# A delta-rule recurrence ahead of two MLPs: VectorE turns the merged inverses, with a new order of the first groups

## The diff under test

TensorE's turning products and ScalarE's copies of them go; VectorE turns the merged inverses with one transpose per part (`turned`), behind the merge of each part. ScalarE copies the cross products of part 0 behind `merged_first` and `norm(1)`. The inversion steps that stood between VectorE's state sums of group 0 are gone from there, and the shares at which it does those of group 1 are others. Eleven identity products (5, 3 and 3) are put about the first merges, and six old ones are taken out. Half of `merge_1(1)` moves between the cross products of part 0. The Gram products of group 2 change place and banks. For group 3 the norm steps come one pair later.

```diff
--- before.py
+++ after.py
@@ -147,8 +147,8 @@
             sem(x) for x in ("sq_done", "ss_part", "ss_rdy", "n0_rdy", "n_rdy", "gam_rdy", "tb_zero"))
         xh_rdy, th_rdy, xt_rdy = sem("xh_rdy"), sem("th_rdy"), sem("xt_rdy")
 
-        x16_rdy, t16_rdy, m1_mm, m1_sb, m2_mm, mt_mm = (
-            sem(x) for x in ("x16_rdy", "t16_rdy", "m1_mm", "m1_sb", "m2_mm", "mt_mm"))
+        x16_rdy, t16_rdy, m1_mm, m1_sb, m2_mm = (
+            sem(x) for x in ("x16_rdy", "t16_rdy", "m1_mm", "m1_sb", "m2_mm"))
         xm_rdy, tm_rdy, xtm_rdy = sem("xm_rdy"), sem("tm_rdy"), sem("xtm_rdy")
         vn_rdy, nb_in = sem("vn_rdy"), sem("nb_in")
         kq_mm, mt_raw, mt_sb = sem("kq_mm"), sem("mt_raw"), sem("mt_sb")
@@ -216,6 +216,10 @@
             b = first + 8 * j
             return b, b, b + 1, b + 3, b + 4, b + 6
 
+        def norm_at(g, j):
+
+            return j + 1 if g == 1 else j
+
         def second(q):
 
             return q < GQ and q % 2 == 1
@@ -240,9 +244,6 @@
 
         def merge_bank(k):
             return (hbank[0], ybank[1], Q)[k]
-
-        def turn_bank(k):
-            return (ybank[2], ybank[0], Q)[k]
 
         def merged_or(q, sem_merged, sem_whole):
 
@@ -464,19 +465,6 @@
                     m.then_inc(m2_mm, 1)
                     filled(bank, xm_rdy, k + 1)
 
-            def merge_t(k):
-
-                g, lo, hi = PART[k]
-                bank = turn_bank(k)
-                take(bank)
-                e.wait_ge(xm_rdy, k + 1)
-                for u in range(lo, hi):
-                    for a in quads[::2]:
-                        m = e.matmul(bank[a, QC * u:QC * u + QC], XH[g % 2][a, u, HC:C],
-                                     ident[a, a.start:a.start + QC], start=True, stop=True)
-                m.then_inc(mt_mm, 1)
-                filled(bank, tm_rdy, k + 1)
-
             def first_cross_a(k):
 
                 e.wait_ge(xm_rdy, k + 1)
@@ -668,19 +656,22 @@
                     e.matmul(bank[:, 0:128], ident[:, :], ident[:, :], start=True, stop=True)
 
             e.wait_ge(gram_sb, GB)
+            keep_busy(5, hbank[0])
             merge_1(0)
+            e.wait_ge(gram_sb, GB + 1)
+            keep_busy(3, hbank[1])
             merge_2(0)
+            keep_busy(3, hbank[1])
             first_cross_a(0)
-            merge_t(0)
+            merge_1(1, range(NU // 2, NU // 2 + 8))
             e.wait_ge(mt_raw, GQ)
             first_cross_b(0)
-            merge_1(1)
+            merge_1(1, range(NU // 2 + 8, NU))
             update_product(0)
             update_product(1)
             merge_2(1)
             output_and_state(0)
             output_and_state(1)
-            merge_t(1)
             first_cross_a(1)
             state_product(2)
             transpose_y(0)
@@ -689,22 +680,21 @@
             first_cross_b(1)
             update_product(2)
             update_product(3)
-            take(ybank[1])
             output_and_state(2)
             output_and_state(3)
             gram_to(2 * GB, ybank[0])
-            keep_busy(6, ybank[1])
             transpose_y(2)
             transpose_y(3)
-            gram_to(2 * GB + 1, ybank[1])
+            units_to(1)
+            gram_to(2 * GB + 1, state_banks[0])
             units_to(2)
             merge_1(2, range(0, NU // 2))
             units_to(3)
-            gram_to(2 * GB + 2, state_banks[0])
+            gram_to(2 * GB + 2, state_banks[1])
             units_to(4)
             merge_1(2, range(NU // 2, NU))
             units_to(5)
-            gram_to(2 * GB + 3, state_banks[1])
+            gram_to(2 * GB + 3, state_banks[0])
             units_to(6)
             merge_2(2, range(0, NU // 2))
             units_to(8)
@@ -712,7 +702,6 @@
             units_to(9)
             e.wait_ge(gram_sb, 3 * GB)
             cross_a(GQ, True)
-            merge_t(2)
             units_to(10)
             cross_b(GQ)
             for g in range(1, NG):
@@ -798,13 +787,6 @@
                     m = e.activation(XH[g % 2][a:a + HC, lo:hi, 0:HC], XH[g % 2][a:a + HC, lo:hi, HC:C], ACT.Copy)
                 m.then_inc(xtm_rdy, 1)
 
-            def merged_t(k):
-                g, lo, hi = PART[k]
-                e.wait_ge(mt_mm, k + 1)
-                for a in (0, 64):
-                    m = e.activation(TH[a:a + HC, lo:hi, 0:QC], columns(turn_bank(k), k)[a:a + HC], ACT.Copy)
-                m.then_inc(tm_rdy, 1)
-
             def first_cross_a(k):
                 e.wait_ge(f_mm, 2 * k + 2)
                 for a in (0, 64):
@@ -916,10 +898,9 @@
             masked_raw(2, PR[:, 1, :])
             masked_raw(3, Q)
             merged_x(0)
-            first_cross_a(0)
-            merged_t(0)
             merged_first(0)
             norm(1)
+            first_cross_a(0)
             first_cross_b(0)
             split_w(0)
             update_out(0)
@@ -927,12 +908,11 @@
             merged_x(1)
             split_w(1)
             output(0)
-            merged_t(1)
+            merged_first(1)
             output(1)
             first_cross_a(1)
             split_w(2)
             transposed(0)
-            merged_first(1)
             transposed(1)
             first_cross_b(1)
             update_out(2)
@@ -943,18 +923,18 @@
             transposed(3)
             norm(2)
             gram_out(2 * GB, ybank[0])
-            gram_out(2 * GB + 1, ybank[1])
+            units_to(2)
+            gram_out(2 * GB + 1, state_banks[0])
             units_to(3)
-            gram_out(2 * GB + 2, state_banks[0])
+            gram_out(2 * GB + 2, state_banks[1])
             units_to(5)
-            gram_out(2 * GB + 3, state_banks[1])
+            gram_out(2 * GB + 3, state_banks[0])
             units_to(8)
             merged_x(2)
             units_to(9)
             cross_a(GQ)
-            merged_t(2)
+            merged_first(2)
             units_to(10)
-            merged_first(2)
             cross_b(GQ)
             for g in range(1, NG):
                 for j in range(GQ):
@@ -973,7 +953,7 @@
                         cross_b(q + 1)
                     units_to(tr - 1)
                     transposed(q)
-                    if g + 2 < NG and j == 1:
+                    if g + 2 < NG and j == norm_at(g, 1):
                         norm(g + 2)
             units_to(2 * NF * (NG - 1) - 1)
 
@@ -1071,6 +1051,12 @@
                                        half[:, 1:1 + QC].unsqueeze(1).to_broadcast([128, hi - lo, QC]),
                                        ALU.mult, ALU.add).then_inc(m1_sb, 1)
 
+            def turned(k):
+
+                g, lo, hi = PART[k]
+                e.wait_ge(xm_rdy, k + 1)
+                e.transpose(TH[:, lo:hi, :], XH[g % 2][:, lo:hi, HC:C]).then_inc(tm_rdy, 1)
+
             def whole_step(g, n):
 
 
@@ -1226,10 +1212,10 @@
                         def fill(more):
                             if F >= NF:
                                 fill_at(phase_of(at[0]) + more / 8, 18)
-                            elif more == 1 and 5 <= at[0] < LEAD:
+                            elif more == 1 and at[0] in (5, 9, 11):
                                 fill_share(2, 1.0, 28)
-                            elif more == 1 and at[0] > LEAD:
-                                fill_at(phase_of(at[0]) + 0.2, 8)
+                            elif more == 1 and at[0] > LEAD and (at[0] - LEAD) % 10 not in (1, 7):
+                                fill_at(phase_of(at[0]) + 0.2, 10)
                         gate(F, fill)
                     at[0] += 1
 
@@ -1253,25 +1239,27 @@
             norm_half(1, 0)
             norm_half(1, 1)
             norm_root(1)
+            turned(0)
             fill_share(1, 0.01)
             norm(1)
+            fill_share(1, 0.22)
             merge_1(1)
+            fill_share(1, 0.36)
+            turned(1)
             for r in (0, 1):
-                fill_share(1, 0.20 + 0.03 * r)
                 state(r)
             for r in (0, 1):
-                fill_share(1, 0.28 + 0.08 * r)
+                fill_share(1, 0.40 + 0.08 * r)
                 state_product(2 + r)
-                fill_share(1, 0.32 + 0.08 * r)
+                fill_share(1, 0.44 + 0.08 * r)
                 transposed(r)
             norm_half(2, 0)
-            fill_share(1, 0.50)
+            fill_share(1, 0.70)
             norm_half(2, 1)
             norm_root(2)
+            fill_share(1, 0.79)
             for r in (0, 1):
-                fill_share(1, 0.62 + 0.03 * r)
                 state(2 + r)
-            fill_share(1, 0.77)
             for r in (0, 1):
                 transposed(2 + r)
             fill_share(1, 0.85)
@@ -1280,6 +1268,8 @@
             finish(1)
             units_to(3)
             merge_1(2)
+            units_to(8)
+            turned(2)
             for g in range(1, NG):
                 ahead = g + 2 < NG
                 for j in range(GQ):
@@ -1292,18 +1282,18 @@
                     units_to(kq - 1)
                     masked(q)
```

(14 more changed lines are left out.)

## The computation

```python
def _attn_ref(q, k, v, beta):            # B, H, S, D = 4, 8, 768, 48
    k_n = k / (np.linalg.norm(k, axis=-1, keepdims=True) + 1e-06)
    state = np.zeros((B, H, D, D), dtype=np.float32)
    for t in range(S):
        y[:, :, t] = np.einsum('bhd,bhde->bhe', q[:, :, t], state)
        v_old = np.einsum('bhde,bhd->bhe', state, k_n[:, :, t])
        state = state + beta_t * np.einsum('bhd,bhe->bhde', k_n[:, :, t], v[:, :, t] - v_old)
    return y

h = x @ w_in                             # x: 3072 x 384, w_in: 384 x 2048
g = np.where(h >= 1, h, np.where(h <= -1, 0.0, (h + 1) ** 2 / 4))
x = g @ w_out                            # first MLP
h = x @ w_in2
g = h * np.clip(h + 3.0, 0.0, 6.0) / 6.0
out = g @ w_out2                         # second MLP
```

## The kernel as it stood

| | |
|---|---|
| time, median of 3 runs | 1076.08 us (1076.0 to 1077.55) |
| the profiled execution's own time | 1068.62 us |
| its span | 1066.8 us |
| PE busy | 1024.6 us, 96% |
| DVE busy | 632.0 us, 59% |
| ACT busy | 480.6 us, 45% |
| POOL busy | 109.0 us, 10% |

### One profiled run, no edit

How to read it: one execution, slowest core, us unless ns; L and a number is a source line. 1 busy time by engine, 2 the same in 40 slices (tenths; PEclk the granted TensorE clock), 3 DMA queues, 4 the chain that set the end, 5 groups by cost and what they waited for, 6 DMA issues and landing times.

```text
span 1066.8 us, 26448 instructions
## 1 busy us (share of the span) xinstructions
PE 1024.6 (96%) x11772; PEld 836.5 (78%) x11772; DVE 632.0 (59%) x1179; ACT 480.6 (45%) x913; POOL 109.0 (10%) x86
## 2 busy tenths in 40 slices
PE   6789989999999999999999999999999999999997
PEld 6777767777777777877788788888888888888886
DVE  7565888688767765876443465654444445454443
ACT  6537646455555554444544575423323233232322
POOL 0512323110000000000000152300000000000000
PEclk8559989999999999999999999999999999999999
DMA  8157456755565555665654586100000000000000
GB/s 316 50 170 248 161 180 213 253 169 173 175 197 179 155 159 164 177 194 156 171 167 135 173 297 197 30 1 30 1 1 30 1 30 1 0 30 1 30 1 30
DMA packets 44050, 129.19 MB, mean 121 GB/s; under 512 B 5408, under 2 KB 6048, under 8 KB 43936
## 3 DMA queue, kind: packets, MB, share of 16 engines
q1 hardware_dynamic: 43936, 127.49, 37.8%
HBM read 110.17 MB, written 17.30 MB: 119 GB/s over the span
## 4 chain that ended last, share of the span: by engine, by line
PE 88%; DVE 6%; ACT 3%; issue 2%; DMA 0%; SPq 0%; ACTq 0%; DVEq 0%
PE ybank L1496 7%; PE ybank L1491 7%; PE ybank L1492 7%; PE ybank L624 5%; PE HB L609 5%; PE HB L611 5%; PE HB L610 5%; PE ybank L625 4%; PE ybank L629 4%; PE HB L1478 4%; PE HB L1477 4%; PE HB L1476 4%; PE Q L556 2%; PE Q L1478 2%; PE Q L1477 2%
## 5 line engine op out<-in xcount | busy, mean ns | idle before, releaser
L1570 DVE SCALAR_TENSOR_TENSOR gf<-ua,ub 128x512 f32<-128x512 f32 x96 | 66.5, 692 | 196.0 <-ACT ub L1529 196.0
L624 PE MATMUL ybank<-ghi,wpair 128*128 128x512 f32 x240 | 102.1, 426 | 7.6 <-DVE ghi L1213 5.3
L609 PE MATMUL HB<-xhi,wpair 128*128 128x512 f32 x240 | 98.5, 410 | 0.4 <-DVE xlo L1203 0.4
L625 PE MATMUL ybank<-ghi,wpair 128*128 128x512 f32 x240 | 95.1, 396 | 0.0
L610 PE MATMUL HB<-xlo,wpair 128*128 128x512 f32 x240 | 93.9, 391 | 0.0
L611 PE MATMUL HB<-xhi,wpair 128*128 128x512 f32 x240 | 93.8, 391 | 0.0
L1210 DVE TENSOR_TENSOR gf<-ua,HB 128x512 f32<-128x512 f32 x80 | 54.5, 682 | 65.1 <-ACT ua L879 64.5
L1528 ACT ACTIVATE ua<-HB 128x512 f32<-128x512 f32 x48 | 28.8, 600 | 141.3 <-PE HB L1478 141.3
L877 ACT ACTIVATE ua<-HB 128x512 f32<-128x512 f32 x80 | 47.8, 597 | 92.2 <-PE HB L611 91.9
L1575 DVE TENSOR_TENSOR glo<-gf,ghi 128x512 fp32r<-128x512 f32 x112 | 86.8, 775 | 3.9
L1491 PE MATMUL ybank<-ghi,w2hi 128*128 128x512 f32 x216 | 84.1, 389 | 0.0
(11 more groups left out here) (237 smaller groups left out, 2305.5 us busy)
## 6 DMA issues: line engine op xcount, KB each, us to landing
wpair<-wsplit SPq DMA_DIRECT2D x160, 384.0 KB, 3.2
kc<-chain_in SPq DMA_DIRECT2D x24, 896.0 KB, 6.2
wraw<-w_mlp SPq DMA_DIRECT2D x32, 384.0 KB, 4.9
wsplit<-wpair SPq DMA_DIRECT2D x16, 768.0 KB, 6.8
kblk<-k_block SPq DMA_DIRECT2D x6, 768.0 KB, 6.7
out_t<-x SPq DMA_DIRECT2D x6, 768.0 KB, 3.3
kg<-gram_in SPq DMA_DIRECT2D x16, 256.0 KB, 3.2
x<-gram_in SPq DMA_DIRECT2D x2, 768.0 KB, 6.1
```

The source lines that it names most:

```text
L609: e.matmul(hbank[F % 2][:, :], wh[:, 0, c], xhi[x][:, k, :], start=k == 0, stop=False)
L624: e.matmul(ybank[k][:, :], wh[:, 1, c], ghi[F % 2][:, :], start=f == 0, stop=False)
L625: e.matmul(ybank[k][:, :], wl[:, 1, c], ghi[F % 2][:, :], start=False, stop=False)
L1570: e.scalar_tensor_tensor(gi[:, :], ua[i][:, :], 6.0, ub[i][:, :], ALU.min, ALU.mult)\
```

## Measured

The edit saved 1.1% of the run time.

The changed kernel takes 1062.83 us (median of 4 executions, 1062.53 to 1063.08) against 1076.82 us before (1076.0 to 1077.72): 14.0 us less, ratio 0.9885, 95% interval 0.9857 to 0.9913 (12.4 us by the ratio). The changed kernel has only these four executions; against the medians of 1072.41 to 1075.88 us that the kernel before had later, beside the experiments, the 14.0 us would be 9.6 to 13.1. The profiled execution of before took 1068.62 us, 8 us less than its timed ones, so these two traces show only 6 us of the 14.

What follows compares the result with a forecast made beforehand. TensorE's own instructions, not only waits, were taken to bound the low-clock stretch before the MLPs' full pace, near 89 us. Gains from removed products, clock and state sums, less a delay, summed to about 9 us: 1067 us, range 1059 to 1073.

Steps and rivals of the forecast that it cites:

- The term for these products: Group 1's turning products, 2.4 us on TensorE between MLP units: removing them was counted as 1.5 us gained.
- The products of group 0: Turning products in the slow stretch before the MLPs' full pace, 4.0 us on TensorE: removing them counted as 3 us gained.
- VectorE's transposes: VectorE's turning in TensorE's place: estimated at 1.05 us for each half of group 0 and 2.1 us for group 1.
- The clock about the first merges: Eleven identity products keep TensorE active in 28 to 32 us; a higher clock counted as 3 us, at most 8.5 in 40 to 60.
- Six old products: Six old identity products removed from TensorE, 1.6 us of its time: counted as 1.5 us gained.
- The state sums: Earlier state sums were to take 1 to 2 us from TensorE's 3.1 us wait near 140 us.
- A delay by VectorE's turn of group 1: VectorE's turn of group 1 may delay a gate of the MLP and give 1 us back.

## Review

### Why the prediction was right in its direction, and where its sum failed

The prediction gave 1067 us with a range of 1059 to 1073 and 0.88 for faster; the kernel takes 1062.83 us. It rested on a sum of about 9 us, against 14.0 measured, so the direction and the range were right and the terms partly were not.

**The main cause.** About half of the gain is the turning of the merged inverses on VectorE. Alone, in the kernel before, it took the time from 1075.88 to 1068.25 us, 7.6 us of the 14.0 (6.0 of 12.4 by the ratios), and most of that comes from group 1, whose 64 small products TensorE did between two units of the MLP: with these alone taken over by VectorE the kernel took 1068.63 us beside 1074.21. With the same 64 products put back on TensorE and read by nobody it took 1073.20 us, so it is their standing there that costs, 4.6 us by the medians, and not ScalarE's copies. Most of the rest lies ahead of the first gate (VectorE's first operation on a hidden block of the MLP): beside a trace of the kernel before at 1076.07 us the changed kernel is 7.9 us ahead there, loses 2.3 us of it by the fourth gate, and gains 6.1 us from the fourth gate to the seventh, where the products of group 1 stood. In that first stretch the turn, the eleven identity products and the new order act together.

**The term for these products was mis-sized.** The prediction took 2.4 us from the row of the products and counted 1.5 us for them. That row came from an execution of 1068.62 us, in which they ran without a break. A second trace of the kernel before, of 1076.07 us, has a wait of 2.40 us in their middle and a low granted clock from 116.4 to 123.3 us; it falls 5.6 us behind the first trace between the fourth and the sixth gate and ends 7.5 us behind it. The prediction had seen both numbers, 1068.62 in the profile and 1076.08 timed, and did not ask what the profile lacked. Nine large products of the same TensorE time in their place cost 1.6 us beside the 4.6 us of the small ones; the ranges of the two kernels overlap, so that the number of instructions is the cause is likely and not shown. A low clock behind such a wait is seen in one trace, and the profiled execution with the unread products had the low stretch without one; how often either comes in the timed executions stays open.

**The products of group 0** were counted at 3 us. The turn of all parts gained 7.6 us and that of group 1 alone 5.6, which leaves about 2, within the doubt of 2 to 3 us between kernels that did not run side by side. VectorE's transposes were estimated at 1.05 and 2.1 us and took 0.71 and 1.24.

**The clock about the first merges**, counted at 3 us, was right in part. The eleven identity products cost 4.0 us of TensorE's busy time, against the 2.9 counted. In 28 to 32 us TensorE was busy for 2.09 of 4 us before, at a mean clock of 0.88, and 3.88 us after, at 1.00; the low stretch that follows went from 44.4 us (31.0 to 75.4) to 37.6 us (33.0 to 70.6). The Trainium skill, page "TensorE: Matmul & The Clock Gate", section "What's actually happening", says that the default state is throttled and activity releases it; the trace agrees in this stretch, where 0.88 became 1.00, and shows less of it behind: from 40 to 60 us before, TensorE was busy for 17.10 of 20 us and stayed at 0.50. And the products pay only in company: added to the kernel before they moved the median by 2.75 us with an interval that includes no change (ratio 0.9964 to 1.0014), with the low stretch still 44.3 us long and the first gate 1.4 us later; beside VectorE's turn they shortened it to 37.5 us, and the kernel took 1065.95 us; taken out of the changed kernel they cost 8.2 us (1071.01). In this last pair the clock is not the reason: its mean from 28 to 76 us is 0.61 with and without them and the low level is granted for the same 37.5 us, but TensorE's waits without a named releaser are 5.0 us with them and 10.7 without, and the first gate comes 4.2 us later. What makes these waits shorter stays open. So the sum of separate terms was wrong in form as well: what a part is worth depends on where the others put the waits.

**Six old products and the Gram copies.** The first hidden product began 6.7 us sooner (75.69 against about 82.4 us) but the first gate, VectorE's first operation on a hidden block of the MLP, 8.5 us sooner (80.0 against 88.5), since ScalarE's second block of Gram copies, 84.19 to 86.5 us before, no longer stands ahead of that gate. ScalarE's timeline before (first fence) and after; `ua` is its first step of a gate:

```profile
84.19 1.54 ACT L764 ACTIVATE KD<-ybank 32x256 f32<-32x256 f32 x4
85.75 0.77 ACT L770 ACTIVATE KO<-ybank 32x256 f32<-32x256 f32 x2
86.54 0.60 ACT L877 ACTIVATE ua<-HB 128x512 f32<-128x512 f32 x1
```

```profile
78.02 0.60 ACT L859 ACTIVATE ua<-HB 128x512 f32<-128x512 f32 x1 [0.75 <-PE HB L599]
...
87.94 0.76 ACT L759 ACTIVATE KO<-PR 32x256 f32<-32x256 f32 x2
88.72 0.60 ACT L859 ACTIVATE ua<-HB 128x512 f32<-128x512 f32 x1
```

The prediction had the six products at 1.5 us and did not count this; no run took the six out alone, so their share is not shown. It did not count either that two blocks of such copies now stand ahead of the third gate: 4.7 us of the lead are lost by the fourth gate, with a low clock from 91.1 to 94.5 us.

**The state sums**, counted at 1 to 2 us, brought nothing there. TensorE's wait of 3.1 us for the state sum is gone, but one of 4.4 us for the masked product took its place, behind VectorE's inversion steps:

```profile
140.48 1.92 DVE L1102 TENSOR_TENSOR Tb<-Tb,prod 128x255 f32<-128x255 f32 x1
142.31 1.11 DVE L1173 TENSOR_TENSOR Rs<-vn,PR 64x384 f32<-64x384 f32 x2
143.46 0.69 DVE L1162 TENSOR_TENSOR MT<-Q,mask 128x512 f32<-128x512 f32 x1
```

This is VectorE's timeline in the changed kernel. TensorE stands idle from 140 to 144 us until MT is written, and the low clock of before (140.2 to 147.1 us) is there again (142.3 to 149.1 us). The lead over the first trace of before falls from 8.0 to 5.2 us from the ninth gate to the tenth, after it had risen from 4.9 us at the sixth; from the sixth gate to the tenth the two take 34.7 and 34.3 us, so the stretch as a whole gained next to nothing.

**A delay by VectorE's turn of group 1**, counted as 1 us to give back, was real where the turn stood alone (TensorE waited 2.4 us for TH) and is absent in the changed kernel. It is absent too in the trace of the kernel before with the turn and the eleven products, so the new shares and order are not what removed it. That order and those shares, with the moved products and the six taken out, are worth 3.1 us by the medians (1065.95 to 1062.83), 5 us by the ratios, which is near the doubt between kernels that did not run side by side. Without the eleven products they are worth nothing: 1071.01 us, against 1068.25 for the turn alone, measured side by side.

### What to carry to other kernels

Where the profiled execution is far quicker than the timed ones, as 1068.6 beside 1076.1 us here, take no term of a sum from it until a trace near the median is seen: 5.6 of the missing 7.5 us lay about one block of 64 small products. Such a block between large products can cost more than its busy time (4.6 us for 2.4 here, where nine large products of the same time cost 1.6, by medians whose ranges overlap), so give such turning to an engine with slack. Test a filler of identity products together with what it stands beside, for alone it may look like nothing; and compare TensorE's idle time with and without it as well as the clock.

### What was not expected of the hardware

- The kernel before has executions from 1065.4 to 1078.7 us, with the longer ones at the lower mean clock (0.972 at 1068.6, 0.969 at 1076.1 us); the changed kernel kept within 0.6 us in four, too few to call it steady: with the turn and the eleven products alone ten executions spread over 6.3 us.
- TensorE waited 2.40 us amid small products, and one packet of the instruction queue moved in that time. The queue moved 93 packets of 16 KB in the whole kernel before and 91 after. The Trainium skill, page "Runtime: NRT & Kernel Launch", section "Instruction fetch mechanics", says that instructions come in blocks of 16 KiB, fetched while the present one is executed, with the crossing mostly hidden. The packets agree with the size; the wait of 2.40 us, for which the trace names no other releaser, suggests that it was not hidden here, which no run proves.
- A VectorE transpose from XH to TH took 708 ns for 128x512 and 1236 ns for 128x1024, beside 2112 ns for the one of 128x1024 from Tb to TH, whose input and output are both addressed in another order.
